# Weights split through PSUM instead of by accumulating loads, a new order of the first loads, and a mixed split at the change of weights

## The edit

In the first layer, chunks 0 to 5 get their low part on TensorE: identity times raw minus identity times high into two PSUM banks, copied out by ScalarE (`split_w`, `w1_low`); chunks 6 to 15 keep the accumulating load, with their split placed behind the first blocks. In the second layer, chunks 0 to 4 keep VectorE's subtraction and chunks 5 to 15 take the accumulating load. The first loads come in another order, with the raw chunks 0 to 3 moved from ScalarE's queue to SyncE's, alpha(6) issued behind `lay_x(3)`, and half of `lay_x(3)` issued by ScalarE. `numerator` is parted into `cubic` and `quadratic`, with other operations between them, `y_end` of a step from 4 on is placed behind the first block of its group, and several operations of the start change places.

```diff
-FIRST = 9
-SPLITS1 = {0: (9, 10), 4: (11, 12), 8: (13, 14, 15)}
-SPLITS2 = {88: (0,), 90: (1,), 92: (2,), 94: (3, 4), 96: (5, 6), 98: (7,), 100: (8, 9), 102: (10,), 104: (11, 12),
-           106: (13, 14), 108: (15,)}
+BY_PE = 6
+FIRST = 6
+SPLITS1 = {0: (6, 7, 8), 4: (9, 10, 11, 12), 8: (13, 14, 15)}
+SPLITS2 = {86: (0,), 88: (1,), 90: (2,), 92: (3,), 94: (4, 5), 96: (6, 7), 98: (8, 9), 100: (10, 11), 102: (12, 13),
+           104: (14, 15)}
+BY_DVE = (0, 1, 2, 3, 4)
+BY_DMA = tuple(f for f in range(FB) if f not in BY_DVE)
...
+        def by_engine(m, f):
+            return f in BY_DVE if m else f < BY_PE
...
+        def apart(f):
+            return PS[:, 2:4, 0:D_MODEL] if f % 2 else PS[:, 0:2, 0:D_MODEL]
...
-            def add_raw(f):
-                e.wait_ge(S["w_neg"], f + 1)
-                e.dma_start(WL[:, f, :], w[0, f], accum_op=ALU.add).then_inc(s_wl[f], 16)
...
+            def add_raw(m, f):
+                e.wait_ge(S["w_neg"], FB - BY_PE + BY_DMA.index(f) + 1 if m else f - BY_PE + 1)
+                e.dma_start(WL[:, f, :], w[m, f], accum_op=ALU.add).then_inc(s_wl[f], 16)
...
             for n in range(BLOCKS):
...
                 for f in SPLITS1.get(n - 3, ()):
-                    add_raw(f)
+                    add_raw(0, f)
+                for f in SPLITS2.get(n - 1, ()):
+                    if f in BY_DMA:
+                        add_raw(1, f)
...
         def sync_program(e):
             def load_alpha(c):
...
             def lay_x(c):
                 e.wait_ge(S["x_low"], c + 1)
-                for to, of in x_place(c):
+                for to, of in itertools.islice(x_place(c), 3 if c == SPT - 1 else 6):
                     e.dma_start(to.bitcast(F32), of.bitcast(F32)).then_inc(S["x_laid"], 16)
...
                     e.wait_ge(S["summed"], BLOCKS - FB + f + 1)
-                e.dma_start((LOW if m else RAW)[:, f, :], w[m, f]).then_inc(s_w[f], 16)
+                e.dma_start((LOW if by_engine(m, f) else RAW)[:, f, :], w[m, f]).then_inc(s_w[f], 16)
...
             load_kq(2)
+            load_w(0, 0)
             load_alpha(3)
...
             load_kq(3)
+            load_w(0, 1)
+            load_v(3)
+            load_alpha(4)
+            load_w(0, 2)
+            load_kq(4)
+            load_w(0, 3)
             e.dma_start(CF[:, :], coef.to_broadcast([P, 6])).then_inc(S["coef"], 16)
+            load_v(4)
+            lay_x(0)
             load_w(0, 4)
-            load_alpha(4)
-            load_v(3)
-            load_kq(4)
             load_alpha(5)
+            load_kq(5)
+            lay_x(1)
             load_w(0, 5)
+            lay_x(2)
+            lay_x(3)
+            load_alpha(6)
             load_w(0, 6)
-            load_v(4)
-            load_kq(5)
-            lay_x(0)
             load_w(0, 7)
-            load_w(0, 8)
-            lay_x(1)
             load_v(5)
-            load_w(0, 9)
-            load_w(0, 10)
-            lay_x(2)
-            load_alpha(6)
-            lay_x(3)
-            for f in range(11, FB):
+            for f in range(8, FB):
                 load_w(0, f)
...
+            def split_w(f):
+                e.wait_ge(S["w_high"], f + 1)
+                e.wait_ge(S["neg_ident"], 1)
+                if f >= 2:
+                    e.wait_ge(S["w1_low"], f - 1)
+                for half in range(2):
+                    to, of = apart(f)[:, half, :], slice(half * D_MODEL, (half + 1) * D_MODEL)
+                    e.matmul(to, IDENT[:, :], LOW[:, f, of], start=True, stop=False)
+                    m = e.matmul(to, MINUS[:, :], WH[:, f, of], start=False, stop=True)
+                m.then_inc(S["w_apart"], 1)
...
                 if m == 0:
-                    e.wait_ge(s_wl[f], 16)
+                    if f < BY_PE:
+                        e.wait_ge(S["w1_low"], BY_PE)
+                    else:
+                        e.wait_ge(s_wl[f], 16)
                     e.wait_ge(S["x_laid"], 96 * (i + 1) * SPT)
...
                 else:
-                    e.wait_ge(S["w_low"], f + 1)
+                    if f in BY_DVE:
+                        e.wait_ge(S["w_low"], BY_DVE.index(f) + 1)
+                    else:
+                        e.wait_ge(s_wl[f], 16 if f < BY_PE else 32)
                     e.wait_ge(S["x2_low"], i - TILES + 1)
...
                     transpose_k(c + 1)
+                if c == 0:
                     keep_warm(4)
+                for f in ((), (0,), (1,), (2, 3), (4, 5))[c]:
+                    split_w(f)
             for n in range(0, BLOCKS, SPT):
...
                     new_state(c)
-                    y_end(c)
                 block_in(n)
...
                     block_out(n - 6)
+                if c < STEPS:
+                    y_end(c)
                 if c + 1 < STEPS:
...
-            def split_w(m, f):
+            def w_high(m, f):
                 e.wait_ge(s_w[f], 16 * (m + 1))
-                e.activation(WH[:, f, :], (LOW if m else RAW)[:, f, :], ACT.Copy).then_inc(S["w_high"], 1)
-                if not m:
-                    e.wait_ge(S["w_high"], f + 1)
-                    e.activation(WL[:, f, :], WH[:, f, :].bitcast(F32), ACT.Copy, scale=-1.0).then_inc(S["w_neg"], 1)
+                e.activation(WH[:, f, :], (LOW if by_engine(m, f) else RAW)[:, f, :], ACT.Copy).then_inc(S["w_high"], 1)
+            def w1_low(f):
+                e.wait_ge(S["w_apart"], f + 1)
+                e.activation(WL[:, f, :].rearrange("p (a n) -> p a n", a=2), apart(f), ACT.Copy).then_inc(S["w1_low"], 1)
+            def w_neg(m, f):
+                e.wait_ge(S["w_high"], m * FB + f + 1)
+                e.activation(WL[:, f, :], WH[:, f, :].bitcast(F32), ACT.Copy, scale=-1.0).then_inc(S["w_neg"], 1)
...
-            for f in range(4):
-                e.dma_start(RAW[:, f, :], w[0, f]).then_inc(s_w[f], 16)
             e.preload_act_table_set("natural_log_exp_and_others")
+            e.wait_ge(S["ident"], 1)
+            e.activation(MINUS[:, :], IDENT[:, :], ACT.Copy, scale=-1.0).then_inc(S["neg_ident"], 1)
             inverse_decay(0)
...
             copy_kt(0)
-            for c in range(SPT):
-                inverse_decay(c + 2)
-                x_high(c)
-                copy_kt(c + 1)
-                if c:
-                    split_w(0, 2 * c - 1)
-                split_w(0, 2 * c)
-                if c == 2:
-                    e.wait_ge(S["coef"], 16)
-                    e.activation(CA[:, 6:8], CF[:, 4:6], ACT.Abs).then_inc(S["abs_b"], 1)
-            split_w(0, 7)
-            split_w(0, 8)
+            inverse_decay(2)
+            x_high(0)
+            copy_kt(1)
+            w_high(0, 0)
+            inverse_decay(3)
+            x_high(1)
+            copy_kt(2)
+            w_high(0, 1)
+            inverse_decay(4)
+            w1_low(0)
+            x_high(2)
+            copy_kt(3)
+            w_high(0, 2)
+            w_high(0, 3)
+            w1_low(1)
+            x_high(3)
+            copy_kt(4)
+            e.wait_ge(S["x_low"], SPT)
+            for to, of in itertools.islice(x_place(SPT - 1), 3, 6):
+                e.dma_start(to.bitcast(F32), of.bitcast(F32)).then_inc(S["x_laid"], 16)
+            w_high(0, 4)
+            w1_low(2)
+            w1_low(3)
+            inverse_decay(5)
+            e.wait_ge(S["coef"], 16)
+            e.activation(CA[:, 6:8], CF[:, 4:6], ACT.Abs).then_inc(S["abs_b"], 1)
+            w_high(0, 5)
+            w1_low(4)
+            w1_low(5)
...
             for n in range(0, FREE, SPT):
...
                 for f in SPLITS1.get(n, ()):
-                    split_w(0, f)
+                    w_high(0, f)
+                    w_neg(0, f)
             g_high(FREE - 4)
...
                 for f in SPLITS2.get(n, ()):
-                    split_w(1, f)
+                    w_high(1, f)
+                    if f in BY_DMA:
+                        w_neg(1, f)
             for n in range(BLOCKS, 2 * BLOCKS, 2):
...
-            def numerator(n):
+            def cubic(n):
+                t3 = work(n, 1)[2]
+                e.wait_ge(S["h_u"], n + 1)
+                e.tensor_tensor(t3, t3, h_bank(n), ALU.mult).then_inc(S["w_made"], 1)
+            def quadratic(n):
                 _, _, t3, t4 = work(n, 1)
...
-                e.wait_ge(S["h_u"], n + 1)
-                e.tensor_tensor(t3, t3, h, ALU.mult).then_inc(S["w_made"], 1)
...
                 e.wait_ge(S["w_made"], n + 1)
-                e.scalar_tensor_tensor(t4, t3, NEG_A[1], h, ALU.add, ALU.mult).then_inc(S["p_made"], 1)
+                e.scalar_tensor_tensor(t4, t3, NEG_A[1], h_bank(n), ALU.add, ALU.mult).then_inc(S["p_made"], 1)
...
             decayed_q(0)
-            for c in range(SPT + 1):
+            for c in range(SPT - 1):
                 scan(c + 2)
...
                 mask(c, 0)
-                if c < SPT:
-                    decayed_k(c + 1)
-                    newton_a(c + 1)
-                    newton_b(c + 1)
```

(105 more changed lines are left out.)

## The computation

```python
# y: (4, 8, 768, 48), a recurrence over 768 positions per head
for t in range(S):
    state = alpha[:, :, t, :, None] * state + np.einsum('bhd,bhe->bhde', k[:, :, t], v[:, :, t])
    y[:, :, t] = np.einsum('bhd,bhde->bhe', q[:, :, t], state)
x = y.transpose(0, 2, 1, 3).reshape(3072, 384)
# first layer, w_in (384, 2048), w_out (2048, 384)
h = x @ w_in
P = a[0] + a[1] * h + a[2] * h * h + a[3] * h * h * h
Q = 1.0 + np.abs(b[0]) * np.abs(h) + np.abs(b[1]) * h * h
x = (P / (Q + 1e-06)) @ w_out
# second layer, weights of its own, same shapes
h = x @ w_in2
sp = np.where(h > 20.0, h, np.log1p(np.exp(np.minimum(h, 20.0))))
out = (h * np.tanh(sp)) @ w_out2
```

## Where the time went without the edit

| | |
|---|---|
| time, median of 3 runs | 972.81 us (972.76 to 974.23) |
| the profiled execution, own time | 971.28 us |
| its span | 969.5 us |
| TensorE (PE) busy | 911.5 us, 94% |
| VectorE (DVE) busy | 878.6 us, 91% |
| ScalarE (ACT) busy | 666.4 us, 69% |
| GpSimd (POOL) busy | 140.6 us, 14% |

### Its profile

One profiled execution on the slowest core, in us unless ns is written; L12 is line 12 of the kernel. 1 busy time (PEld: TensorE's weight loads), 2 busy tenths in 40 slices (PEclk: granted clock), 3 DMA queues, 4 the chain that ended last, 5 costly groups with the idle time before them and its releaser, 6 DMA issues.

```text
span 969.5 us, 14077 instructions
## 1 busy us (share of the span) xinstructions
PE 911.5 (94%) x5126; PEld 739.7 (76%) x5126; DVE 878.6 (91%) x1027; ACT 666.4 (69%) x836; POOL 140.6 (14%) x123
## 2 busy tenths in 40 slices
PE   7557999999999999999999988899999999999997
PEld 7435778877778778878878766788888888888885
DVE  6549999999999999999888999999999999999995
ACT  3739987887877887787897775565555555655552
POOL 0212332222222222222223200000000000000000
PEclk9869999999999999999999999999999999999999
DMA  9984442223322223320214320010010010000000
GB/s 277 258 211 96 86 102 55 53 68 83 96 54 53 86 55 84 73 79 17 82 39 141 98 82 1 33 59 6 1 66 1 1 66 0 33 1 1 34 1 32
DMA packets 41588, 64.62 MB, mean 67 GB/s; under 512 B 4656, under 2 KB 26160, under 8 KB 41520
## 3 DMA queue, kind: packets, MB, share of 16 engines
q1 hardware_dynamic: 38640, 55.86, 20.3%
q0 software_dynamic: 2304, 6.29, 3.6%
q10 hardware_dynamic: 576, 1.57, 0.5%
HBM read 44.83 MB, written 9.44 MB: 56 GB/s over the span
## 4 chain that ended last, share of the span: by engine, by line
PE 51%; DVE 25%; issue 6%; ACT 6%; DMA 6%; SPq 4%; POOL 2%; DVEq 0%; POOLq 0%; ACTq 0%
PE PS L398 8%; PE PS L399 8%; PE PS L400 8%; PE PS L416 8%; PE PS L417 8%; PE PS L418 8%; DVE T L755 4%; DMA LD<-akq 4%; DVE T L745 4%; DVE T L737 3%; POOL T L197 2%; DVE GL L760 2%; SPq L229 2%; DVE T L712 2%; DVE SM L681 1%
## 5 line engine op out<-in xcount | busy, mean ns | idle before, releaser
L398 PE MATMUL PS<-X,WH 128*128 128x512 f32 x576 | 231.7, 402 | 11.3 <-DVE WL L705 7.3
L416 PE MATMUL PS<-GH,WH 128*128 128x512 f32 x576 | 225.3, 391 | 6.2 <-DVE GL L760 4.1
L399 PE MATMUL PS<-X,WH 128*128 128x512 f32 x576 | 225.4, 391 | 0.0
L400 PE MATMUL PS<-X,WL 128*128 128x512 f32 x576 | 225.4, 391 | 0.0
L417 PE MATMUL PS<-GL,WH 128*128 128x512 f32 x576 | 224.4, 390 | 0.0
L418 PE MATMUL PS<-GH,WL 128*128 128x512 f32 x576 | 224.4, 390 | 0.0
L538 ACT ACTIVATE GH<-T 128x1024 fp32r<-128x1024 f32 x96 | 101.7, 1059 | 136.0 <-DVE T L755 133.1
L197 POOL TENSOR_TENSOR T<-T 128x512 f32<-128x512 f32 x96 | 125.5, 1310 | 374.1 <-DVE T L745 126.7
L398 PEld LDWEIGHTS PS<-X,WH 128*128 128x128 f32 x576 | 108.6, 189 | 41.3 <-DVE WL L705 9.5
L416 PEld LDWEIGHTS PS<-GH,WH 128*128 128x128 f32 x576 | 108.4, 188 | 31.5 <-DVE GL L760 6.2
L529 ACT ACTIVATE T<-T,CA 128x1024 f32<-128x1024 f32 x96 | 110.4, 1150 | 30.6 <-POOL T L197 27.6
(11 more groups left out here) (70 smaller groups left out, 1002.6 us busy)
## 6 DMA issues: line engine op xcount, KB each, us to landing
LD<-akq SPq DMA_DIRECT2D x20, 448.0 KB, 4.2
WL<-w POOLq DMA_DIRECT2D x16, 384.0 KB, 8.4
LOW<-w SPq DMA_DIRECT2D x16, 384.0 KB, 3.0
X<-XA SPq DMA_DIRECT2D x42, 144.0 KB, 2.7
RAW<-w SPq DMA_DIRECT2D x12, 384.0 KB, 13.2
x<-XO SPq DMA_DIRECT2D x6, 768.0 KB, 3.7
QK<-x SPq DMA_DIRECT2D x6, 768.0 KB, 4.5
y<-XO SPq DMA_DIRECT2D x6, 768.0 KB, 3.6
```

Of the source, the lines that this page charges most:

```text
L398: e.matmul(h, WH[:, f, wk], XH[:, b, k, :], start=k == 0, stop=False)
L399: e.matmul(h, WH[:, f, wk], XL[:, b, k, :], start=False, stop=False)
L400: last = e.matmul(h, WL[:, f, wk], XH[:, b, k, :], start=False, stop=k == KT - 1)
L416: e.matmul(bank[j], WH[:, f, wj], GH[:, b, :], start=start, stop=False)
```

## On the chip

Change in run time: -2.5%.

| | before | after |
|---|---|---|
| time, median | 973.52 us (4 runs, 972.76 to 974.49) | 948.88 us (4 runs, 948.41 to 949.36) |
| ratio | 1 | 0.9746, 95% interval 0.9730 to 0.9763 |
| span of the profiled execution | 969.5 us | 946.7 us |
| TensorE busy | 911.5 us | 921.0 us |
| VectorE busy | 878.6 us | 862.4 us |

The account below looks back on a forecast made before the run. TensorE was taken to set the pace, busy 97.2 of 100 us, losing time at the start and the change of weights. The terms -12 + 2 - 6 - 1 = -17 us gave 956 us, range 946 to 967 us.

Parts of the forecast that it names:

- The start: Up to the first block: alpha(6) landed near 45 us, first block at 49 to 53 us instead of 63.14, 12 us won.
- What is given back behind the first block: Behind the first blocks: ScalarE must split three more chunks, some 0.84 us for each of two operations; 2 us lost.
- The steady part: Later y and interleaved cubic and quadratic steps: little to win where only 2.8 us in 100 are idle; 1 us won.
- The change of weights: From 540 to 700 us: eleven of 16 low parts leave VectorE, 10.5 us of its work; 6 us won.
- The way to a slower time: Behind the first blocks: accumulating loads of chunks 6 to 8 each waited for, 3 x 8.33 = 25 us; slower at all 0.07.

## Review

### Why the prediction came out as it did

The main cause of the 24.6 us is that two stretches where TensorE stood or limped were closed. The first block starts at 44.8 us instead of 63.1, because the load of alpha of step 6 (alpha(6) for short), which it hangs on, lands by 40.6 us instead of 57.6; and blocks 96 to 112, the change of weights, take 64.7 us instead of 78.6, since VectorE, which set the pace there, lost work and got it in a better order. The prediction, 956 us, named both places and both mechanisms and was 7 us too high. That its sum of -17 us came so near is in part luck: each of its four terms was mis-sized, two of them came out 14.5 us better and the other two 8.7 us worse.

- **The start, predicted -12 us, measured -18.2.** The chain was read rightly: in-order queue of SyncE, late alpha(6), scan, mask, first block. The step that missed is the estimate that alpha(6) would land near 45 us, for which no sum was given. It was issued at 37.4 us instead of 49.3, and scanned from 40.6 us. With five raw chunks alone put back ahead of it, the first block came 5.9 us later: alpha(6) was issued 2.9 us later and took 6.74 us to land instead of 3.2. With the accumulating loads alone put back, the first block came 1.0 us later, which is no more than kernels with the same start differ by, but block 16 came 6 to 8 us later. That the parts feed each other, as a load waits longer where the DMA engines are full, fits these numbers and is not shown apart from the other changes of the start. The 24 products that make the low parts on TensorE took about 10 us in all, 0.83 us for each half chunk, and kept it busy in time in which it would have waited, as predicted; the last of them ended some 0.8 us behind the mask. About 1 us of the 18.2 is `y_end` moved behind the first block, and no gain.
- **What is given back behind the first block, predicted 2 us, measured 6.0.** Three more chunks on ScalarE are 3 x 1.7 = 5 us of work, of which 2 us were counted. From 50 to 100 us ScalarE is busy for 8.3 to 9.8 of every 10 us, and with four chunks behind one group, blocks 8 and 9 took 16.5 us instead of 10.9. The trace of the kernel before had shown the price: chunks 9 and 10 were split from 77 to 81 us, and TensorE was busy for only 6.09 of the 10 us behind it. TensorE was also granted half speed three times between 60 and 100 us, for 3.4 us each, against once from 66 to 110 us before. Its waits from 45 to 110 us name VectorE, which itself waited 6.0 us for ScalarE up to 80 us:

```profile
PE PS L340 <- DVE QK L726: 5.9, 2, 3.8
PE PS L436 <- DVE T L792: 3.2, 1, 3.2
```

  No kernel was run with another spread of these chunks, so that this part is read from the trace and not shown by a run.
- **The steady part, predicted -1 us, measured +3.7.** A share of 97.2% busy was taken to mean that there is little to win, and a loss was not priced. About 1 us of the 3.7 is the moved `y_end`, which the start had gained. With the old weave put back in the kernel after (the order of the recurrence's operations inside a group of four blocks), the kernel was 3.6 us faster, though TensorE's busy share was no higher (99.29 us of 100 from 200 to 300 us). The Trainium skill warns in "Perfetto Trace Analysis", section "Identifying the Most-Contended Engine", that matmul busy time is not a good measure of how close a kernel is to its limit, as matmuls are pipelined. The trace agrees: TensorE was busy for 100.00 us of 100 from 200 to 300 us in the kernel after, against 99.02 before, and a regular group took 0.32 us longer.
- **The change of weights, predicted -6 us, measured -14.3.** Less work for VectorE was worth 6.1 us with all else equal, which is the size predicted. What was not counted is the other two thirds: splitting each chunk some blocks sooner, 5.1 us, and the new places inside an iteration, 4.4 us. The last chunks had been split at blocks 106 and 108 for use at 109 to 111, and with the earlier table alone TensorE's waits for low parts of the weights, 7.2 us, were gone.
- **The way to a slower time, accumulating loads waited for in full (981 us), did not come.** TensorE never waits for such a load in the kernel after. With chunks 0 to 5 on them too, TensorE waited 12.0 us at once, but for work behind the load of alpha(7), which took 16.70 us instead of 9.6.

Summed from the trace: -18.2 + 6.0 + 3.7 - 14.3 = -22.8 us, and the spans differ by 22.8 us.

### What to carry to other kernels

Where a queue is served in order and the DMA engines are full, put the load that the next block hangs on ahead of everything that is needed later, and take traffic off at the same time: here, by block 16, either measure alone gave about 4 us and both, with the smaller changes of the start, 10 to 12. When work is handed over to fill a slot ahead of its use, the distance between the two counts as much as who does it: moving chunks sooner and reordering gave 9.5 us, the change of engine 6.1. And mark the start of every block in both traces before believing a busy share: it showed a loss in a part where TensorE was 99 to 100% busy, and the kernel without that edit was the fastest of all, at 945.3 us. See to it, though, that both stretches hold the same work: one group of matmuls moved across the mark looked like 1 us gained at the start and 1 us lost behind it.

### What the runs showed of the hardware

- In the kernel before, from 30 to 60 us, the accumulating loads took 17.2% of the engines' window per MB (54.1 / 3.15), the plain transfers, small layout pieces among them, 13.1% (55.7 / 4.26). With the accumulating loads of chunks 0 to 5 put back in the new order, one alpha load took 3.39 us to land and the next, issued 12 us later behind ten raw chunks, 16.70 us; without them, in the kernel after, 3.2 and 9.6 us.
- Short stalls of TensorE behind the first block cost twice: from 60 to 110 us it was granted half speed for three stretches of 3.4 us (63.3, 70.1 and 94.0 us). In the kernel before, which stood from about 40 us on, it was granted half speed from 42.8 to 63.3 us.
- Three kernels whose first 80 blocks are those of the kernel after, line for line, reached block 16 at 134.9 to 135.3 us instead of 133.2. A difference of up to 2 us there is therefore not shown to come from an edit.
